# Attention stage of a three-stage kernel: both experts of a pair in one step, scores in row halves of TensorE, weighing in fp32 in column halves, projections between the steps

### What does this kernel compute?

```python
def _moe2_ref(x, w_gate, wq, wk, wv, wo):
    # x (4, 768, 384); w_gate (384, 4); wq, wk, wv (4, 384, 64); wo (4, 64, 384)
    logits = x @ w_gate
    topk = np.argpartition(-logits, 2, axis=-1)[..., :2]
    sel = np.take_along_axis(logits, topk, axis=-1)
    sel = sel - sel.max(-1, keepdims=True)
    w = np.exp(sel)
    w /= w.sum(-1, keepdims=True) + 1e-09
    for e in range(4):
        q, k, v = x @ wq[e], x @ wk[e], x @ wv[e]
        scores = scale * (q @ k.transpose(0, 2, 1))
        scores = np.where(causal, -1000000000.0, scores)
        scores = scores - scores.max(-1, keepdims=True)
        a = np.exp(scores)
        a /= a.sum(-1, keepdims=True) + 1e-09
        ye = a @ v @ wo[e]
        for kk in range(2):
            out += (topk[:, :, kk] == e)[..., None] * w[:, :, kk:kk + 1] * ye
    return out
```

### What does the change do?

Only the attention stage is touched. One row of 48 steps runs over all batches; a step has one query tile of both experts of a pair. Scores are made straight from q and k in three fp32r products of 64 rows for each expert, one expert in rows 0 to 63, the other in rows 64 to 127, issued in turn, each into its own banks; the mask is added first. The stacking DMAs and their tiles go. The tiles of scores use four banks, so that the steps of query tiles 0, 4 and 5 wait for both exponentials of the step before. The probabilities are transposed in groups of up to four blocks, copied once as fp32, by ScalarE and VectorE in turn. Four steps behind the scores, v is weighed in plain fp32, one expert's output on partitions 0 to 63, the other's on 64 to 127. q, k, v of the next batch and the output projections of the last one are spread between the steps, all through two banks. The first batch's q and k of one pair and its v are made ahead of step 0, as before the first steps in the old kernel.

```diff
--- before.py
+++ after.py
...
+    STEPS = NEP * C
+    NT = B * STEPS
     NA = 4
-    NAT = 3
+    NAT = 2
+    LAG = 2
+    LAG_V = 4
+    QK_PARTS = ((0, 0), (1, 0), (0, 1), (1, 1))
+
+    def place(t):
+        b, step = divmod(t, STEPS)
+        return b, step // C, step % C
+
+    def turn_groups(i):
+
+        return [(n, min(n + 4, 2 * i + 2)) for n in range(0, 2 * i + 2, 4)]
+
...
+    def extras(t):
+
+        b, ep, i = place(t)
+        if t >= NT:
+            rest = {1: (2, 3), 3: (4, 5)}.get(t - NT, ())
+            return [], [], [("out", B - 1, c) for c in rest]
+        if ep == 0:
+            qk = [("qk", b, 1, i)] if i < 4 else []
+            before = [("out", b - 1, {1: 2, 3: 3, 4: 4, 5: 5}[i])] if b > 0 and i in (1, 3, 4, 5) else []
+            return qk, before, []
+        if i == 5:
+            return [("out", b, 0)], [("out", b, 1)], []
+        if b + 1 == B:
+            return [], [], []
+        v = [("v", b + 1, c) for c in ((0, 1), (2,), (3,), (4,), (5,))[i]]
+        qk = [("qk", b + 1, 0, i - 1)] if i > 0 else []
+        return v[:1], v[1:] + qk, []
+
+    rows = [[("qk", 0, 0, n) for n in range(4)] + [("v", 0, c) for c in range(C)]]
+    for t in range(NT + LAG_V):
+        first, second, third = extras(t)
+        weigh = [("o", (t - LAG_V) // 2)] if t >= LAG_V and t % 2 == 0 else []
+        rows.append((first, second, weigh + third))
...
-        qq_hi = sb("qq_hi", [P, 2, S], F32R)
-        qq_lo = sb("qq_lo", [P, 2, S], F32R)
-        kk = sb("kk", [P, 2, S], F32R)
...
-        at_hi = sb("at_hi", [P, NAT, C, 2 * P], F32R)
-        at_lo = sb("at_lo", [P, NAT, C, 2 * P], F32R)
-        at_dg = sb("at_dg", [P, NAT, P])
-        o_t = sb("o_t", [P, NEP, S])
+        a = sb("a", [P, NA, 2, S])
+        at = sb("at", [P, NAT, 2 * C, 2 * P])
...
+        def score_tile(i, e):
+
+            n = P * (i + 1)
+            start = 1024 * e + (512 * (i % 2) if i < 4 else 512 - n // 2)
+            return start, n
...
-            def stack(b, e):
-                row, slot = HD * (e % 2), e % 2
-                if e == 0:
-                    wait(sp, pj_lo, NPJ * b + 4)
-                elif e >= 2:
-                    wait(sp, sc_psum, NT * b + C * (e - 1))
-                for dst, top, bottom in ((kk, k_hi, k_lo), (qq_hi, q_hi, q_hi), (qq_lo, q_lo, q_lo)):
-                    for half, src in enumerate((top, bottom)):
-                        sp.dma_start(dst[HD * half:HD * (half + 1), slot, :].bitcast(F32),
-                                     src[row:row + HD, e // 2, :].bitcast(F32)).then_inc(stacked[slot], 16)
-
...
+            def scale(t):
+                b, ep, i = place(t)
+                if t % STEPS == 0:
+                    pool.wait_ge(gate_ready, 2 * b + 2)
+                pool.wait_ge(rden_ready, t + 1)
+                for e in range(2):
+                    probs = a[:, t % NA, e, 0:P * (i + 1)]
+                    G.tensor_scalar(probs, probs, rden[:, t % STEPS, e:e + 1], gate[:, b % 2, 2 * ep + e, i:i + 1],
+                                    ALU.mult, ALU.mult).then_inc(a_scaled, 1)
+
...
+            def exp(t):
+                _, _, i = place(t)
+                if t >= NA:
+                    act.wait_ge(at_psum, turned[t - NA + 1])
+                for e in range(2):
+                    act.wait_ge(nmax_ready, 2 * t + e + 1)
+                    start, n = score_tile(i, e)
+                    A.activation(a[:, t % NA, e, 0:n], ps[:, start:start + n], ACT.Exp, bias=nmax[:, t % STEPS, e:e + 1],
+                                 accum_out=den[:, t % STEPS, e:e + 1]).then_inc(exp_ready, 1)
+
+            def take_turned(t):
+                i, un = t % C, t // 2
+                for n, (lo, hi) in enumerate(turn_groups(i)):
+                    q = turned[t] + n
+                    if q % 2 == 0:
+                        act.wait_ge(at_psum, q + 1)
+                        if un >= NAT:
+                            act.wait_ge(x_psum, number[("o", un - NAT)] + 1)
+                        A.activation(at[:, un % NAT, lo:hi, P * (i % 2):P * (i % 2 + 1)],
+                                     bank[4][:, 0:P * (hi - lo)].rearrange("p (n s) -> p n s", s=P),
+                                     ACT.Copy).then_inc(at_by_act, 1)
+
...
+                elif kind == "o":
+                    b, ep, pr = unit(g[1])
+                    cols = slice(2 * P * pr, 2 * P * (pr + 1))
+                    dve.wait_ge(x_hi, hi_of(g))
+                    V.tensor_tensor(o_lo[:, ep, cols], src[:, 0:2 * P], o_hi[:, ep, cols].bitcast(F32),
+                                    ALU.subtract).then_inc(x_lo, 1)
...
+            def row_max(t):
+                for e in range(2):
+                    start, n = score_tile(t % C, e)
+                    dve.wait_ge(sc_psum, 2 * t + e + 1)
+                    V.tensor_reduce(nmax[:, t % STEPS, e:e + 1], ps[:, start:start + n], AX_X, ALU.max,
+                                    negate=True).then_inc(nmax_ready, 1)
+
+            def invert_sum(t):
+                dve.wait_ge(exp_ready, 2 * t + 2)
+                V.tensor_scalar(den[:, t % STEPS], den[:, t % STEPS], 1e-9, None, ALU.add).then_inc(den_ready, 1)
+                dve.wait_ge(den_ready, t + 1)
+                V.reciprocal(rden[:, t % STEPS], den[:, t % STEPS]).then_inc(rden_ready, 1)
+
...
+                elif kind == "o":
+                    un = g[1]
+                    b, ep, pr = unit(un)
+                    slot, q = un % NAT, turned[2 * un + 2]
+                    pe.wait_ge(at_by_act, by_act(q))
+                    pe.wait_ge(at_by_dve, by_dve(q))
+                    if ep == 0 and pr == 0:
+                        pe.wait_ge(x_hi, hi_of(("v", b, C - 1)))
+                    for j in range(2 * pr + 2):
+                        first = P if j == 2 * pr + 1 else 0
+                        for e in range(2):
+                            cols = slice(HD * (2 * ep + e), HD * (2 * ep + e + 1))
+                            m = mm(dst[HD * e:HD * (e + 1), first:2 * P], vg[:, b % 2, j, cols],
+                                   at[:, slot, 2 * j + e, first:2 * P], start=(j == 0), stop=(j == 2 * pr + 1),
+                                   skip_group_check=True)
...
+            def scores(t):
+                b, ep, i = place(t)
+                if i in (0, 3):
+                    pe.wait_ge(x_lo, lo_of(("qk", b, ep, 1 if i == 0 else 3)))
+                wait(pe, exp_ready, 2 * t if i in (0, 4, 5) else 2 * (t - 1))
+                tiles = [score_tile(i, e) for e in range(2)]
+                for e, (start, n) in enumerate(tiles):
+                    mm(ps[:, start + P * i:start + P * (i + 1)], identb[:], negmask[:], start=True, stop=False,
+                       skip_group_check=True)
+                n = max(P * (i + 1), 2 * P)
+                cuts = (0, n) if i < 4 else (0, n // 2, n)
+                for lo, hi in zip(cuts[:-1], cuts[1:]):
+                    for part, (q, k) in enumerate(((q_lo, k_hi), (q_hi, k_lo), (q_hi, k_hi))):
+                        for e, (start, _) in enumerate(tiles):
+                            rows_e = slice(HD * e, HD * (e + 1))
+                            m = mm(ps[:, start + lo:start + hi], q[rows_e, ep, P * i:P * (i + 1)], k[rows_e, ep, lo:hi],
+                                   start=(part == 0 and hi < n), stop=(part == 2), skip_group_check=True)
+                            if part == 2 and hi == n:
+                                m.then_inc(sc_psum, 1)
+
+            def turn_a(t):
+                i = t % C
+                pe.wait_ge(a_scaled, 2 * t + 2)
+                for n, (lo, hi) in enumerate(turn_groups(i)):
+                    q = turned[t] + n
+                    if q >= 2:
+                        pe.wait_ge((at_by_act, at_by_dve)[q % 2], q // 2)
+                    for x in range(lo, hi):
+                        j, e = divmod(x, 2)
+                        m = nc.tensor.transpose(bank[4 + q % 2][:, P * (x - lo):P * (x - lo + 1)],
+                                                a[:, t % NA, e, P * j:P * (j + 1)], ident[:])
+                    m.then_inc(at_psum, 1)
+
+            for g in rows[0]:
+                group(g)
+            for t in range(NT + LAG_V):
+                first, second, third = rows[t + 1]
+                if t < NT:
+                    scores(t)
+                for g in first:
+                    group(g)
+                if LAG <= t < NT + LAG:
+                    turn_a(t - LAG)
+                for g in second + third:
+                    group(g)
```

More of the change, by code:

```diff
@@ L885, in attention @@
     SCALE = float(HD) ** -0.5
[L886 to L890, removed]
-    NA = 4
-    NAT = 3
[L893 to L910, removed]
@@ new lines, in attention @@
+    rows = [[("qk", 0, 0, n) for n in range(4)] + [("v", 0, c) for c in range(C)]]
[3 more added lines that the diff above has]
+        rows.append((first, second, weigh + third))
```

(139 more changed lines are left out.)

348 lines of the change are left out of this document (89 added, 259 removed).

### Where does the old version spend its time?

The page is one execution under the profiler, slowest core; times in us unless marked ns, Lnnn a source line. Parts: engine busy times, 40 slices in busy tenths (PEclk is TensorE's granted clock), DMA queues, the critical chain, the costliest instruction groups (busy, mean ns, idle before and its releaser), DMA issues. The chain is left out here.

```text
span 737.2 us, 12717 instructions
## 1 busy us (share of the span) xinstructions
PE 629.1 (85%) x4617; PEld 559.7 (76%) x4617; DVE 462.9 (63%) x923; ACT 415.0 (56%) x1044; POOL 186.4 (25%) x202
## 2 busy tenths in 40 slices
PE   2788979793899999999995398989798979998897
PEld 1676768682799999999994386779576967787676
DVE  6999999954647667557563246644665356635663
ACT  2556565645556656656652346843577347814773
POOL 1444444400000000000000404560357115630552
PEclk9988787876899999999999599999999999999999
DMA  9459597316200300300100364305630365016501
GB/s 336 138 86 226 111 305 165 121 35 168 79 1 1 128 2 0 128 0 1 64 1 20 110 132 125 66 27 137 159 66 1 107 170 112 1 64 129 111 19 65
DMA packets 29950, 68.49 MB, mean 93 GB/s; under 512 B 8460, under 2 KB 16036, under 8 KB 29028
## 3 DMA queue, kind: packets, MB, share of 16 engines
q1 hardware_dynamic: 29892, 67.73, 35.1%
HBM read 34.69 MB, written 14.16 MB: 66 GB/s over the span
## 5 line engine op out<-in xcount | busy, mean ns | idle before, releaser
L1069 POOL TENSOR_SCALAR att_a<-att_a,att_rden,att_gate 128x128 f32<-128x128 f32 (+2 forms) x96 | 68.6, 715 | 179.6 <-DVE att_rden L1246 178.8
L1130 ACT ACTIVATE att_a<-att_ps,att_nmax 128x128 f32<-128x128 f32 (+2 forms) x96 | 60.7, 632 | 33.1 <-DVE att_nmax L1237 32.8
L1339 PE MATMUL att_ps<-att_ident,att_a 128*128 128x128 f32 x336 | 60.1, 291 | 17.4 <-POOL att_a L1069 13.4
L73 PE MATMUL hid_ps<-hid_g_lo,hid_w_hi 128*128 128x384 f32 x192 | 67.7, 353 | 7.8 <-DVE hid_g_lo L806 7.8
L73 PE MATMUL hid_ps<-hid_x_lo,hid_w_hi 128*128 128x384 f32 x192 | 66.5, 346 | 6.3 <-ACT hid_conv_sb L769 5.5
L74 PE MATMUL hid_ps<-hid_g_hi,hid_w_lo 128*128 128x384 f32 x192 | 66.5, 347 | 0.0
L75 PE MATMUL hid_ps<-hid_g_hi,hid_w_hi 128*128 128x384 f32 x192 | 66.5, 347 | 0.0
L796 DVE SCALAR_TENSOR_TENSOR hid_cv<-hid_h,hid_conv_sb,hid_cv 128x768 f32<-128x768 f32 x64 | 65.0, 1016 | 2.1 <-ACT hid_cv L729 0.9
L75 PE MATMUL hid_ps<-hid_x_hi,hid_w_hi 128*128 128x384 f32 x192 | 65.7, 342 | 0.0
L74 PE MATMUL hid_ps<-hid_x_hi,hid_w_lo 128*128 128x384 f32 x192 | 65.6, 342 | 0.0
L1237 DVE TENSOR_REDUCE att_nmax<-att_ps 128x1 f32<-128x128 f32 (+2 forms) x96 | 59.3, 617 | 4.4 <-PE att_ps L1327 4.0
(11 more groups left out here) (156 smaller groups left out, 1747.0 us busy)
## 6 DMA issues: line engine op xcount, KB each, us to landing
att_qq_hi<-att_q_hi SPq DMA_DIRECT2D x32, 192.0 KB, 3.7
att_qq_lo<-att_q_lo SPq DMA_DIRECT2D x32, 192.0 KB, 4.1
rec_kr<-in_kr_img SPq DMA_DIRECT2D x10, 576.0 KB, 9.9
rec_kr<-in_kr_img SPq DMA_DIRECT2D x3, 1536.0 KB, 9.6
rec_v_n<-in_v_img SPq DMA_DIRECT2D x8, 576.0 KB, 10.9
x_features<-rec_x_p SPq DMA_DIRECT2D x16, 288.0 KB, 11.2
hid_x_t<-x_features SPq DMA_DIRECT2D x12, 384.0 KB, 5.4
z_features<-hid_z_t SPq DMA_DIRECT2D x4, 1152.0 KB, 4.9
```

Source lines behind the costliest of these rows:

```text
L73: nc.tensor.matmul(dst, xh, yl, start=start, stop=False, skip_group_check=True)
L1069: G.tensor_scalar(probs, probs, rden[:, t:t + 1], gate[:].rearrange("p e c -> p (e c)")[:, t:t + 1], ALU.mult, ALU.mult).then_inc(a_scaled, 1)
L1130: A.activation(a[:, t % NA, 0:n], ps[:, 1024 * (t % 2):1024 * (t % 2) + n], ACT.Exp, bias=nmax[:, t:t + 1], accum_out=den[:, t:t + 1]).the ...
L1339: m = nc.tensor.transpose(bank[TB[q % 3]][:, P * (j - lo):P * (j - lo + 1)], a[:, t % NA, P * j:P * (j + 1)], ident[:])
```

### How fast was the old version?

| | before |
|---|---|
| median of 3 runs (lowest to highest) | 735.56 us (734.35 to 737.66) |
| span of the profiled execution | 737.2 us |
| TensorE busy, matmul (weight load) | 629.1 us, 85% (559.7 us, 76%) |
| VectorE busy | 462.9 us, 63% |
| ScalarE busy | 415.0 us, 56% |
| GpSimd busy | 186.4 us, 25% |
| granted TensorE clock, mean | 0.931 |
| first matmul of the attention stage | at 415.00 us |
| wait of that matmul for att_z_lo from GpSimd | 13.91 us |
| ScalarE exponential from att_ps, 128x768 / 128x512, mean | 894 / 683 ns, x16 each |
| accumulator read behind each exponential | 196 ns, x96 |
| VectorE row maximum, 128x768 / 128x640, mean | 948 / 817 ns, x16 each |

### Faster or slower?

New time over old: 0.9566, so faster.

The changed kernel takes 704.59 us (median of 4 runs, 702.33 to 705.93) where the old one took 736.43 us (4 runs): a ratio of 0.9566, 95% interval 0.9534 to 0.9597. It is 31.8 us faster; 664 us were forecast, with a range of 636 to 700.

The account below looks back on a forecast made before the run. The prediction took TensorE to bound the attention stage. From 735.6 us it took 46 (weighing), 12 (scores) and 20 (seams), added 10 (waits of paired steps), and gave 664 us, range 636 to 700.

Parts of the forecast that it names:

- TensorE bounds the stage: Attention stage from 415 us to the end: TensorE busy 295 of 353 us, VectorE 181, ScalarE 194.
- The halves work side by side: Scores and weighing of two experts overlap in halves of TensorE; scores then take 31 us, otherwise 62.
- The path by which it would have ended slower: Halves do not overlap: scores 19 us more, weighing 9 less, paired chain some 20 without seams: 766 us; slower 0.05.
- Weighing saves 39 to 54 us: Weighing products on TensorE: 69 us before, 15 us after, or 30 at the diagonal's 0.18 us per 128 columns.
- the ten records in 0.72 us: The recurrence's alternating-halves products, read as ten, less a last one of about 0.3: some 0.09 us a pair.
- Scores save 12 us: Score products on TensorE: 43 us before, 31 us after if the row halves overlap.
- Seams give back 20 us: Projections between the steps fill waits at the batch ends and keep the clock up: 20 us back.
- the paired chain costs 10: Steps 0, 4 and 5 of a pair wait for both experts' maxima and exponentials, partly covered: 10 us lost.

### Why was the prediction wrong in size?

The changed kernel took 704.6 us, not 664: it won 31.8 us where 72 were forecast. The main cause of what was won is less work on TensorE, which bounds most of the attention stage. Its weighing fell from 75.6 to 41.3 us and its scores from 55.4 to 41.2, 48.5 us together. Of this 19.6 us were lost again on products that the change left alone, the mask with them; TensorE's idle time fell by 6.1 us. Two steps failed: the saving on the weighing was taken 12 us too high, and the longer time of the products that stay the same stood in no term. Step by step:

- **TensorE bounds the stage: right.** With the products of the two column halves no longer neighbours, TensorE's work grew by 21.1 us and the time by 22.7 us; with one pass for each weighing product, work fell by 26.6 us and the time by 22.6 us.
- **The halves work side by side: right.** With both experts' scores made from the same row half, TensorE's scores took 73.3 us instead of 41.2 and the kernel 725.96 us. The path by which it would have ended slower did not come.
- **Weighing saves 39 to 54 us, counted as 46: too much, 34.3 measured.** The mistake was one of reading. The trace keeps a fp32 product as two records, so the ten records in 0.72 us, by which the forecast priced the new weighing, were five products and not ten. A side-by-side pair of 256 columns was priced at 0.18 us, with 0.36 as the worst case; it is 0.46 us (five and a half such pairs in 2.53 us). Read as five products, the same row gives about 0.22 us for a pair of 128 columns and 37 us for the whole weighing, near the 41.3 measured; the forecast had 15 to 30. The old kernel's part, 69 us, was 7 below the 75.6 measured.
- **Scores save 12 us: right, 14.2 measured, though both sides of the difference were low**: 43 us were counted before and 31 after, where 55.4 and 41.2 were measured. The two errors nearly cancel, which is luck. Some 6 of the 14.2 us are the shift between rows of the account that the last point but one names.
- **Seams give back 20 us, the paired chain costs 10: the first about right, the second too small.** With the projections put back into blocks at the batch ends, everything else as changed, the kernel took 726.69 us: spreading them is worth 22 us. That kernel idles 45.5 us on TensorE where the old kernel idled 35.5, so the waits that pairing opens are the 10 us forecast. But 39.8 us of its work, instead of 19.5, started at the lower clock, which by estimate costs another 10 us, and no term of the chain's cost had that. In the change seams and chain together come to a gain of some 2 us where 10 were forecast: 6.1 us less idle time, against about 4 us more for the clock (26.7 us of its work started at the lower level). The change also keeps a wait of its own making: 2.4 us in each of three batch seams for the third split of z, with the clock at its lower level behind it. Doing these splits one step earlier gave 692.4 us, 12 us better.
- **Not priced at all: what the unchanged products lose.** The same q, k, v, output and transposing products and the mask took 172.0 us instead of 152.4. Read record by record, 6.9 of the 19.6 us are the lower clock, which fell more on these products than before and less on the scores. About 6 only moved from one row of the account to another: in the old kernel a last transpose was followed after 0.03 us, and the score product behind it held TensorE for 0.32 us instead of 0.23. About 5 sit at the first and last products of groups, where the form of the products or the way the array is divided changes, and under 2 elsewhere. That a change between full array and row halves costs time is shown: two more of them in each step, with the same products, cost 14.8 us, 0.15 us each, and a pair of score products behind the mask takes 0.34 us to the next start instead of 0.24. How much such changes cost in the changed kernel as a whole, part of it inside the scores and the weighing, no run shows. Another cost is mixed into it: in the old kernel a fp32 product behind a fp32r one, both 64 columns wide, started after 0.21 us where neighbours are 0.12 apart.
- **A slip in adding.** 735.6 - 46 - 12 - 20 + 10 is 667.6, not 664.

The terms forecast a saving of 68 us. Less 12 on the weighing, 4 on idle time and 20 on the unchanged products, and with 2 more on the scores, that is 34 to 35, and the profiled stage is shorter by 35.2 us. The range, to 700, missed since it allowed for the price of the halves but not for a cost that no part of the sum named.

### What carries over to other kernels?

Before a cost is taken from a row, compare the count of the records with the products that the code issues; a fp32 product here has two records. When two small products are packed into halves of TensorE, price each change between full array and row halves as well (0.09 to 0.15 us here), and keep waits and full-array products out from between the two. When steps are paired, their latency grows with the pair: look for work to fill it and see that what this work needs is ready a step earlier, for such a wait costs clock besides.

### What did the runs show of the hardware that was not expected?

TensorE started row-half products out of the program's order: with three products of one expert ahead of three of the other they still started in twos, and the kernel took 703.6 us against 704.6. In column halves it reached less far than the length of a large group: 8 records took 0.81 us in either order, 24 records 2.53 us alternating and 4.31 us one half after the other, where twice the alternating time would be 5.06. In that group the second expert's first record started at 554.93 us, ahead of the last three of the first expert's twelve, at 555.14, 555.35 and 555.46 us. The Trainium skill ("TensorE: Matmul & The Clock Gate", The mechanism, on packing small matmuls) calls matmuls strictly ordered in start and end; here the starts are not, and the measurement decides. The program's order is that of the source; the trace does not show in which order the products were handed to TensorE. A wait with a full-array product between the experts ended the pairing: scores grew by 24.3 us.

In the old kernel, going from a 64-column fp32r product to a full-array transpose cost nothing that its timeline shows (0.12 us to the next start, as between neighbours), whereas each entry into the row halves cost about 0.1 us. Going from a fp32r to a fp32 product did cost, with both in column halves: 0.21 us to the next start in all 32 cases, 0.09 us more than between fp32r neighbours. So not every change of form is one of how the array is divided, and the two prices were not separated.
